# Unused matmuls in TensorE's gaps during the first ten groups of a two-layer fp32 MLP behind a gated scan

## The edit

TensorE does 73 more matmuls of the form that it did ahead of the first product: 12 ahead of up1(2), 20 ahead of down1(0), 13 ahead of down1(2), 9 ahead of up1(8), 12 ahead of down1(7) and 7 ahead of down1(8). Each multiplies a 128 x 128 block of w_in1 by 512 columns of it and writes to y2[:, 0, :], and each row of them stands before the waits of its product. Nothing else is changed.

```diff
 AHEAD = 9
+AHEAD_UP1 = {2: 12, 8: 9}
+AHEAD_DOWN1 = {0: 20, 2: 13, 7: 12, 8: 7}
...
+            def ahead(count):
+
+                for _ in range(count):
+                    nc.tensor.matmul(y2[:, 0, :], win[0][0][:, 0, 0:P], win[0][0][:, 0, 0:TOK], start=True, stop=True)
+
             def up1(n):
                 t, s = divmod(n, STEPS)
+                ahead(AHEAD_UP1.get(n, 0))
                 if n == 0:
                     up1_first()
                     return
...
             def down1(n):
                 t, s = divmod(n, STEPS)
+                ahead(AHEAD_DOWN1.get(n, 0))
                 weight_wait(1, n)
...
-
             hi_wait(pe, 0)
-            for _ in range(AHEAD):
-                nc.tensor.matmul(y2[:, 0, :], win[0][0][:, 0, 0:P], win[0][0][:, 0, 0:TOK], start=True, stop=True)
+            ahead(AHEAD)
```

## The computation

```python
sig = 1.0 / (1.0 + np.exp(-f_logit))
f = lower_bound + (1.0 - lower_bound) * sig
for t in range(S):                       # S = 6080, D = 256
    h = f[:, t] * h + (1.0 - f[:, t]) * x[:, t]
    y[:, t] = h
# first MLP, w_in 256 x 2048, w_out 2048 x 256
h = y @ w_in
P = a[0] + a[1] * h + a[2] * h**2 + a[3] * h**3
Q = 1.0 + abs(b[0]) * abs(h) + abs(b[1]) * h**2
y = (P / (Q + 1e-6)) @ w_out
# second MLP
r = np.maximum(y @ w_in2, 0.0)
out = (r * r) @ w_out2
```

## The kernel as it stood

| what | value |
|---|---|
| median of 3 runs | 1089.86 us (1089.46 to 1090.16) |
| profiled execution, its own time | 1094.19 us |
| its span in the profile | 1092.4 us |
| mean granted TensorE clock | 0.984 |
| TensorE busy | 1057.3 us (97%), 4617 matmuls |
| VectorE busy | 953.3 us (87%) |
| ScalarE busy | 880.3 us (81%) |
| TensorE waits up to 160 us, for GpSimd's g_lo | 14.0 us in 5 waits |
| TensorE waits up to 160 us, for VectorE's p_sb | 5.0 us in 3 waits |
| for VectorE's x_lo, before up1(8) | 2.7 us |
| for VectorE's g_lo, before down1(9) | 2.0 us |

### Profiler output for the unedited kernel

How to read it: one execution, slowest core, us unless ns; L and a number is a source line. 1 busy time by engine, 2 the same in 40 slices (tenths; PEclk the granted TensorE clock), 3 DMA queues, 4 the chain that set the end, 5 groups by cost and what they waited for, 6 DMA issues and landing times.

```text
span 1092.4 us, 12182 instructions
## 1 busy us (share of the span) xinstructions
PE 1057.3 (97%) x4617; PEld 878.1 (80%) x4617; DVE 953.3 (87%) x807; ACT 880.3 (81%) x887; POOL 250.6 (23%) x122
## 2 busy tenths in 40 slices
PE   5687999999999999999999999999999999999998
PEld 4666888888888888888888888888888888888887
DVE  6998899998998999999999899899899999887722
ACT  6877788887888888878887888788888887887654
POOL 3463221222221221212121212121212121212000
PEclk9788999999999999999999999999999999999999
DMA  6675210010000000001000001000000000000000
GB/s 208 128 153 104 39 40 1 17 26 14 20 20 20 20 19 20 20 10 29 20 10 29 1 20 39 1 20 20 20 20 20 20 20 1 1 20 1 0 20 20
DMA packets 21146, 33.61 MB, mean 31 GB/s; under 512 B 1376, under 2 KB 9312, under 8 KB 21088
## 3 DMA queue, kind: packets, MB, share of 16 engines
q1 hardware_dynamic: 11616, 20.55, 5.9%
q0 software_dynamic: 9056, 11.54, 5.4%
q10 hardware_dynamic: 416, 0.75, 0.2%
HBM read 26.61 MB, written 6.23 MB: 30 GB/s over the span
## 4 chain that ended last, share of the span: by engine, by line
PE 90%; DVE 4%; issue 2%; ACT 2%; DMA 1%; POOL 0%; DVEq 0%; ACTq 0%; POOLq 0%
PE y L260 45%; PE h L260 44%; DVE g_hi L579 1%; DVE lin_sb L569 1%; DVE relu_sb L584 1%; ACT q_sb L445 0%; DVE relu_sb L586 0%; DVE p_sb L572 0%; DMA win_hi<-moe_w_in_dram 0%; PE y L346 0%; DMA gate_first<-f_logit_dram 0%; DVE p_sb L590 0%; PE h L291 0%; DVE q_sb L588 0%; DVE g_lo L592 0%
## 5 line engine op out<-in xcount | busy, mean ns | idle before, releaser
L694 POOL TENSOR_TENSOR g_lo<-relu_sb,g_hi 128x1024 fp32r<-128x1024 f32 (+1 forms) x85 | 203.3, 2391 | 714.7 <-ACT q_sb L445 689.0
L260 PE MATMUL y<-g_hi,wout_hi 128*128 128x512 f32 (+1 forms) x768 | 301.5, 393 | 16.4 <-POOL g_lo L687 14.0
L260 PE MATMUL h<-x_hi,win_hi 128*128 128x512 f32 (+1 forms) x764 | 298.6, 391 | 7.7 <-DVE p_sb L572 5.0
L260 PE MATMUL y<-g_lo,wout_hi 128*128 128x512 f32 (+1 forms) x768 | 300.6, 391 | 0.0
L260 PE MATMUL y<-g_hi,wout_lo 128*128 128x512 f32 (+1 forms) x768 | 300.4, 391 | 0.0
L260 PE MATMUL h<-x_lo,win_hi 128*128 128x512 f32 (+1 forms) x764 | 297.9, 390 | 0.0
L260 PE MATMUL h<-x_hi,win_lo 128*128 128x512 f32 (+1 forms) x764 | 297.7, 390 | 0.0
L424 ACT ACTIVATE relu_sb<-h 128x1024 f32<-128x1024 f32 (+1 forms) x96 | 97.8, 1018 | 146.3 <-PE h L260 129.1
L260 PEld LDWEIGHTS y<-g_hi,wout_hi 128*128 128x128 f32 x768 | 146.6, 191 | 48.3 <-issue 15.7
L569 DVE TENSOR_TENSOR lin_sb<-lin_sb,h 128x1024 f32<-128x1024 f32 (+1 forms) x96 | 115.4, 1202 | 75.3 <-ACT q_sb L445 75.1
L260 PEld LDWEIGHTS h<-x_hi,win_hi 128*128 128x128 f32 x764 | 144.8, 189 | 38.4 <-issue 4.8
(11 more groups left out here) (68 smaller groups left out, 955.0 us busy)
## 6 DMA issues: line engine op xcount, KB each, us to landing
hid_sb<-x_dram SPq DMA_DIRECT2D x11, 512.0 KB, 3.7
gate_sb<-f_logit_dram SPq DMA_DIRECT2D x20, 256.0 KB, 2.6
out_dram<-y_sb SPq DMA_DIRECT2D x10, 512.0 KB, 2.8
wout_hi<-moe_w_out_dram POOLq DMA_DIRECT2D x6, 512.0 KB, 4.4
wout_lo<-moe_w_out_dram POOLq DMA_DIRECT2D x6, 512.0 KB, 6.9
win_hi<-moe_w_in_dram POOLq DMA_DIRECT2D x5, 512.0 KB, 4.2
win_lo<-moe_w_in_dram POOLq DMA_DIRECT2D x5, 512.0 KB, 7.5
win_raw<-moe_w_in_dram SPq DMA_DIRECT2D x2, 512.0 KB, 8.1
```

The source lines that it names most:

```text
L260: last = nc.tensor.matmul(dst, w[wi], m[mi], start=start and i == 0, stop=stop and i == 2)
L694: nc.gpsimd.tensor_tensor(lo, act2, hi.bitcast(F32), ALU.subtract).then_inc(g2lo_done, 1)
```

## Forecast, written ahead of the run

TensorE bounds the stage behind about 110 us; ahead of it VectorE sets the pace, waiting for TensorE at two places. Gains of 1.4 + 2.9 + 1.8 = 6.1 us give 1084.0 us, range 1082.6 to 1086.6.

## Timing with the edit

The edit hardly moved the run time (-0.23%).

| | before | after |
|---|---|---|
| median, 20 executions each | 1089.74 us | 1087.99 us |
| lowest to highest | 1089.07 to 1094.41 us | 1087.61 to 1088.85 us |
| mean of the 20 | 1090.21 us | 1088.11 us |
| profiled execution | 1094.19 us | 1088.85 us |
| its span, its mean granted clock | 1092.4 us, 0.984 | 1087.0 us, 0.997 |

The ratio of after to before is 0.9977, with a 95% interval of 0.9970 to 0.9985: some 2.5 us less by the ratio, 1.75 us by the medians. The forecast was 6.1 us less. The two profiled executions, though, differ by 5.3 us. The one of before lies 4.45 us above the median of its own kernel, the one of after 0.86 us above that of its own.

A forecast was written before the change was run, and what follows sets the result against it.

The forecast's parts named there:

- no idle time behind 110 us: TensorE's stretch behind about 110 us: it has no idle time left, so the end is set by how early it begins.
- fit in idle time: The 73 added products: about 0.22 us each at full clock, mostly within TensorE's idle time, so they bring only the clock.
- bring nothing: Gaps up to that of down1(2): they lie beside a VectorE busy from 31 to 69 us, so no gain is counted.
- The way to the other side: Clock falls despite the products: 0.43 us each, 1.1 us late ahead of each of up1(8) and down1(7), for 1092 us.
- 1.4 at up1(8): up1(8): 5.50 us at half clock, some 2.8 at full; of VectorE's 1.41 us wait behind it, 1.37 us come back.
- 2.9 at down1(7) with up1(10): down1(7) and up1(10): 3.0 us too long; VectorE's 3.14 us wait behind them takes nearly all, 2.9 us.
- 1.8 at down1(9): down1(9): 4.60 us, mostly at half clock; 1.8 us less expected at full clock, with perhaps three chances in four.
- the 1.3 forecast: Idle time left ahead of down1(9), about 1.3 us; a wait of 1.34 us had left the clock at full.
- the three places: up1(8), down1(7) with up1(10), and down1(9): the places where the forecast counted its gains.

## Looking back

### Why the prediction was wrong

A block is here the 12 matmuls of one product, and numerator(n) the stretch of VectorE's work on group n that waits for up1(n).

**What held.** The forecast said that TensorE has no idle time behind 110 us, so that the time is set by how early that stretch begins; the trace after the change has TensorE busy for 60.00 of 60 us from 140 to 200 us, as before. It said that the added products fit in idle time and pay only by keeping the clock at full: from 82 to 92 us the mean granted clock rose from 0.67 (part of the stretch at 1.2, part at 2.4 GHz) to 1.00. It said that the 45 products ahead of up1(2), down1(0) and down1(2) bring nothing: with those 45 alone the kernel took 1090.68 us beside 1090.13 (ratio 0.9998, interval 0.9988 to 1.0008), and with the other 28 alone 1087.88 us, the gain of all 73. Its reason, that VectorE is busy without a gap beside them, held in the kernel before; in the profiled execution with the 45 alone VectorE did wait 0.82 us. The way to the other side, in which the clock falls in spite of the products, did not come; its price of 1.1 us was low for down1(7), where 12 products of 0.43 us at half clock in a gap of 3.76 us make 1.4 us.

**The step that failed: the starting point.** The forecast added up 6.1 us, 1.4 at up1(8), 2.9 at down1(7) with up1(10), and 1.8 at down1(9), all read from one execution, and took the sum from the median, 1089.86 us (1083.8 us, stated as 1084.0). But that execution had taken 1094.19 us. It was a rare one, in which TensorE ran all or most of each of these blocks at 1.2 GHz: of 79 other executions of that kernel, 6 took 1093.9 us or more. In a second profiled execution of the same kernel, of 1089.68 us, up1(8) and down1(9) ran at 2.4 GHz already, without any added product, though the idle times ahead of them were the same (2.71 and 2.71 us, 2.02 and 2.05 us). Two of the three terms of the sum, 3.2 of the 6.1 us, were thus gains that the usual execution did not have to give. The third was smaller there too: down1(7) and up1(10) took 6.98 us instead of 8.17, and VectorE waited 1.94 us behind them instead of 3.14. Filling the gap took that wait down to 0.37 us, so this term is 1.6 us and not 2.9.

Taken from the execution that it was read from, the sum gives 1094.19 - 6.1 = 1088.1 us, and the median after is 1087.99. That it comes so close is partly luck, as the profiled execution of after took 1088.85 us, 5.3 us less than that of before.

**The main cause of the measured gain.** In the usual execution one block is left at half clock on VectorE's path, down1(7), after the longest gap, 4.41 us. It took 4.23 us, and 2.67 us in a kernel with 12 unused products ahead of it and none of the other 61; VectorE's wait before numerator(10) fell from 1.94 to 0.37 us, and the median from 1089.84 to 1088.12 us (ratio 0.9986, interval 0.9977 to 0.9995). That is 1.7 us by the medians, against 1.75 us for all 73 products. Without those 12, but with the 9 ahead of up1(8) and the 7 ahead of down1(8), the median stayed at 1089.84 us.

**Where the rest of the forecast is.** It is in the spread. Of 26 executions of before on one chip, 6 lay between 1091.3 and 1092.3 us and 2 at 1094 us; with the whole change the 20 executions reached from 1087.61 to 1088.85 us. The mean fell by 2.1 us where the median fell by 1.75. Which products take the longer executions away is less sure. With the 16 ahead of up1(8) and down1(8) alone no execution of 11 passed 1090.50 us, where 5 of 21 of before did, which chance alone would give about one time in ten. With the 12 ahead of down1(7) alone 4 of 11 were still 1.7 us above the others, and none of these four was traced.

**Sizes.** Between the two traces of the forecast's own pair, down1(9) ends 5.4 us earlier (101.65 + 3.06 against 105.49 + 4.60), for 6.1. numerator(8) came 1.17 us earlier instead of 1.37, and numerator(10) 3.84 us instead of 4.3. The forecast set down1(7) with up1(10) at 5.17 us for full clock, where they took 5.49, so that VectorE's wait shrank by 2.69 us, from 3.14 to 0.45, and not by 2.9. down1(9) itself gave back 4.60 - 3.06 = 1.54 us instead of 1.8. These are small beside the 4.3 us between the execution that was read and the median that the sum was taken from. That down1(9) would be met at full clock came true, after 0.90 us of idle time instead of the 1.3 forecast; but the usual execution of before had it at full clock after 2.05 us.

**Was it to be seen?** There was a warning in the table of before: a profiled execution of 1094.19 us beside three from 1089.46 to 1090.16. A gap of 4 us between the execution that is read and the one that is timed, with blocks at half clock in the trace, is a reason to ask which of them the usual execution has. The Trainium skill, "TensorE: Matmul & The Clock Gate", section "What's actually happening", says that the number of matmuls that one kernel runs at the low clock at its start differs from run to run. The traces show such a difference in mid-kernel: the same 12 products of up1(8) took the half clock in one execution and the full clock in the other.

### What to carry to other kernels

Before a gain is read from one trace, compare its time with the median: what is taken from the trace must be taken from the trace's own time, or first be cut to what a usual execution shows. After the same idle time a block can be at full clock in one execution and at half in the next, as up1(8) and down1(9) were, while down1(7) was at half in every trace that left its gap open. A cure at a place of the first kind takes away the longest executions at most, and the median moves by the block that is at half clock as a rule. Of 73 unused products, the 12 ahead of the longest gap on VectorE's path brought the median's gain. The 45 at places beside the path brought none, and with the 13 ahead of down1(2) the half clock was met at the next gap, that of down1(3), in the execution that was traced.

### What the runs showed of the hardware

- The clock after a gap is not settled by the gap alone. After 2.71 us of idle time up1(8) ran at half clock in one execution of the kernel before and at full clock in another; after 2.02 us down1(9) ran mostly at half clock, from 0.4 us behind its start, and after 2.05 us at full. After 3.76 to 4.41 us down1(7) ran at half clock, for all or most of its length, in each of the four traces without products in that gap. What decides between the two in a given execution stays open.
- Executions of the same program spread over 5 us, 0.5%: 1089.07 to 1094.41 us in 20 executions of before, and 1087.61 to 1088.85 us in 20 with the gaps filled. Two executions of before, 4.51 us apart, differ by 4.03 us in how fast the three places are passed, by half or full clock, and by 0.52 us in how early numerator(2), the third piece of VectorE's work on the groups, begins.
- A block that gets its full clock back ends earlier and can so make the next gap longer. With the early 45 alone the gap ahead of down1(3) was 3.16 us instead of 0.62, and down1(3) ran at half clock.
